# Channel attention and two MLPs on one core: the first group's staging copies, the square sums, the load order and the last store are rearranged

### Which function is being tuned?

```python
qn = q / (np.linalg.norm(q, axis=1, keepdims=True) + 1e-06)   # q, k, v: 1 x 6080 x 256
kn = k / (np.linalg.norm(k, axis=1, keepdims=True) + 1e-06)
s = kn.transpose(0, 2, 1) @ qn / tau                           # 256 x 256
a = softmax(s, axis=-1)                                        # sum + 1e-9
x = (v @ a).reshape(6080, 256)
g = np.maximum(x @ w_in1, 0) ** 2                              # w_in1: 256 x 2048
y = g @ w_out1                                                 # w_out1: 2048 x 256
h = y @ w_in2
g = h * np.clip(h + 3, 0, 6) / 6
out = g @ w_out2
```

### Which lines change?

ScalarE's staging of units (3, 0), (2, 1) and (3, 1) comes after the second snapshot of step 0, the unit that TensorE does inside step 0 is (3, 0) instead of (2, 1), and the rounding of forms and of w_out1 is spread differently over the prologue and the first steps on ScalarE and VectorE. The square sums have one accumulator and five buffers instead of two accumulators and four, with one fold instead of two. The column sums of the squares are taken one score block earlier, and the broadcast of q's norms is one matmul of 256 columns. The first quarter of w_in1 is loaded ahead of the first input block. The last half store is issued by ScalarE.

```diff
-    NORM_AT, QINV_AT, TRANSPOSE_AT = 4, 9, 14
-    SQUARES = tuple((c, r) for c in (1, 2) for r in (0, 2)) + (None,) + tuple((c, r) for c in range(3, LAST) for r in (0, 2)) + ((LAST, 0), (LAST, 2))
-    FOLD_4 = SQUARES.index((9, 0))
-    FOLD_2 = SQUARES.index((LAST, 2))
+    NORM_AT, QINV_AT, TRANSPOSE_AT = 3, 8, 14
+    SQUARES = ((0, 2),) + tuple((c, r) for c in (1, 2) for r in (0, 2)) + (None,) + tuple((c, r) for c in range(3, LAST) for r in (0, 2)) + ((LAST, 0), (LAST, 2))
     PAIRED = 3
     WARM = 8
-    AW_FIRST = ((0, 0), (1, 0), None, (2, 0), (0, 1), (1, 1), (3, 0), (3, 1))
-    AW_INSIDE = (2, 1)
+    AW_FIRST = ((0, 0), (1, 0), None, (2, 0), (0, 1), (1, 1), (3, 1), (2, 1))
+    AW_INSIDE = (3, 0)
...
-    FIRST_FORMS = {n: 2 + n for n in range(6)}
-    FIRST_WO_HI = {0: (0, 1), 1: (2, 3), 2: (4, 5), 3: (6, 7)}
-    FIRST_WO_LO = {0: (0,), 1: (1,), 2: (2, 3), 3: (4, 5), 4: (6, 7)}
-    FORMS_AT = {41 + g: STEPS + g for g in range(STEPS)}
-    WO_AT = {42 + g: STEPS + g for g in range(STEPS)}
+    FORMS_AT = {**{n: 2 + n for n in range(2, 6)}, **{41 + g: STEPS + g for g in range(STEPS)}}
+    WO_AT = {2: (3,), 3: (4, 5), 4: (6, 7), **{42 + g: (STEPS + g,) for g in range(STEPS)}}
...
-            sq = [early[:, a * W:a * W + CHUNK].rearrange("p (s r c) -> p s r c", s=2, r=GROUP) for a in (76, 58)]
-            sq = [buf[:, i] for buf in sq for i in range(2)]
-            ssum = early[:, 62 * W:66 * W].rearrange("p (s r c) -> p s r c", s=2, r=GROUP)
+            sq = [early[:, a * W:(a + 2) * W].rearrange("p (r c) -> p r c", c=C) for a in (76, 78, 58, 60, 64)]
+            ssum = early[:, 62 * W:64 * W].rearrange("p (s r c) -> p s r c", s=2, r=2)
...
+                if b == 1:
+                    load_x(0)
...
-            for i in range(2):
-                sp.wait_ge(out_ready, 4 * (SPANS - 1) + 3 + i)
-                cols = slice(i * w // 2, (i + 1) * w // 2)
-                sp.dma_start(outT[P:C, at + i * w // 2:at + (i + 1) * w // 2], out_t[:, 1, cols]).then_inc(out_stored, 16)
+            sp.wait_ge(out_ready, 4 * (SPANS - 1) + 3)
+            sp.dma_start(outT[P:C, at:at + w // 2], out_t[:, 1, 0:w // 2]).then_inc(out_stored, 16)
...
-            for i in range(GROUP // 2):
-                rows = slice(2 * i, 2 * i + 2)
-                act.wait_ge(pair_loaded[0][i], 32)
-                nc.scalar.activation(ssum[:, :, rows], chunks[0][:, :, rows], ACT.Square).then_inc(sums_begun, 1)
+            act.wait_ge(pair_loaded[0][0], 32)
+            nc.scalar.activation(ssum, chunks[0][:, :, 0:2], ACT.Square).then_inc(sums_begun, 1)
             for i, item in enumerate(SQUARES):
-                wait(act, square_added, i - 3)
-                to = sq[i % 4]
+                wait(act, square_added, i - len(sq) + 1)
+                to = sq[i % len(sq)]
...
             round_wi1(0)
+            act.wait_ge(scored, 1)
+            nc.scalar.activation(raw[:, 0, :], score_ps[0], ACT.Copy).then_inc(raw_ready, 1)
             round_x(0, B11)
             round_x(0, B21)
-            act.wait_ge(scored, 1)
-            nc.scalar.activation(raw[:, 0, :], score_ps[0], ACT.Copy).then_inc(raw_ready, 1)
             act.wait_ge(normsq_ready, 1)
             nc.scalar.activation(root[:, :], normsq_ps, ACT.Sqrt).then_inc(root_ready, 1)
+            nc.scalar.activation(table_t[:, 1:2], table_t[:, 1:2], ACT.Exp)
+            round_x(0, T1)
             round_wi1(1)
-            nc.scalar.activation(table_t[:, 1:2], table_t[:, 1:2], ACT.Exp)
             round_wi1(2)
             softmax_exp(0)
             copy_eT(0)
+            round_wi1(3)
             act.wait_ge(scored, 2)
             nc.scalar.activation(raw[:, 1, :], score_ps[1], ACT.Copy).then_inc(raw_ready, 1)
-            round_x(0, T1)
+            softmax_exp(1)
+            stage_aw(0, 0)
             round_x(0, T2)
+            copy_eT(1)
             round_x(0, T3)
-            softmax_exp(1)
-            copy_eT(1)
-            round_wi1(3)
-            stage_aw(0, 0)
             stage_aw(1, 0)
-            stage_aw(0, 1)
-            stage_aw(2, 0)
-            round_forms(0)
-            round_forms(1)
-            stage_aw(1, 1)
             round_x(0, B22)
             round_x(0, T4)
+            stage_aw(0, 1)
+            round_wo(0)
+            round_forms(0)
+            stage_aw(2, 0)
+            stage_aw(1, 1)
+            round_wo(1)
 
             X_AT = {0: (B11,), 1: (B21, T1), 2: (T2,), 3: (T3, B22), 4: (T4,)}
             X_FIRST = {6: (B11, B21, T1), 7: (T2, T3, B22, T4)}
@@ -499,10 +491,8 @@
                 w_prev = half((n - 1) // STEPS) if n else w
                 second = n >= HALF_N
                 snap1(n, w)
-                for i in FIRST_WO_HI.get(n, ()):
-                    round_wo(i)
                 if n == 0:
-                    stage_aw(3, 0)
+                    round_forms(1)
                 if n > 0:
                     if n - 1 < HALF_N:
                         square(n - 1, K21, w_prev)
@@ -511,12 +501,16 @@
                     relu(n, K11, w)
                 snap5(n, w)
                 round_g(n, K11, w)
+                snap2(n, w)
                 if n == 0:
+                    stage_aw(3, 0)
                     stage_aw(2, 1)
-                    stage_aw(3, 1)
-                snap2(n, w)
-                if n in WO_AT:
-                    round_wo(WO_AT[n])
+                if n == 1:
+                    round_wo(2)
+                    round_forms(2)
+                    round_forms(3)
+                for i in WO_AT.get(n, ()):
+                    round_wo(i)
...
                     relu(n, K22, w)
+                    if n == 0:
+                        stage_aw(3, 1)
                     square(n, K22, w)
-                    if n > 0 and n in FIRST_FORMS:
-                        round_forms(FIRST_FORMS[n])
...
+            at = base(SPANS - 1)
+            act.wait_ge(out_ready, 4 * SPANS)
+            act.dma_start(outT[P:C, at + w // 2:at + w], out_t[:, 1, w // 2:w]).then_inc(out_stored, 16)
...
-            dve.wait_ge(sums_begun, 2)
+            dve.wait_ge(sums_begun, 1)
             for i, item in enumerate(SQUARES):
-                if i == FOLD_4:
-                    dve.wait_ge(square_added, i)
-                    nc.vector.tensor_tensor(ssum[:, :, 0:2], ssum[:, :, 0:2], ssum[:, :, 2:4], ALU.add).then_inc(sums_folded, 1)
+                wait(dve, square_added, i)
+                src = sq[i % len(sq)]
+                if item == (LAST, 2):
+                    nc.vector.tensor_tensor(ssum[:, :, 0], ssum[:, :, 0], ssum[:, :, 1], ALU.add).then_inc(sums_folded, 1)
                     dve.wait_ge(sums_folded, 1)
-                if i == FOLD_2:
-                    dve.wait_ge(square_added, i)
-                    nc.vector.tensor_tensor(ssum[:, :, 0], ssum[:, :, 0], ssum[:, :, 1], ALU.add).then_inc(sums_folded, 1)
-                    dve.wait_ge(sums_folded, 2)
                 dve.wait_ge(squared, i + 1)
                 if item is None:
-                    acc, src = ssum[0:REST, :, 0], sq[i % 4][0:REST, 0:2]
+                    acc, src = ssum[0:REST, :, 0], src[0:REST, 0:2]
                 elif item == (LAST, 2):
-                    acc, src = ssum[:, :, 0], sq[i % 4][:, 0:2]
-                else:
-                    r = item[1] if i < FOLD_4 else 0
-                    acc, src = ssum[:, :, r:r + 2], sq[i % 4].rearrange("p (s r) c -> p s r c", s=2)
-                wait(dve, square_added, i if i >= FOLD_4 or None in SQUARES[max(i - 1, 0):i + 1] else i - 1)
+                    acc, src = ssum[:, :, 0], src[:, 0:2]
+                else:
+                    acc, src = ssum, src.rearrange("p (s r) c -> p s r c", s=2)
                 nc.vector.tensor_tensor(acc, acc, src, ALU.add).then_inc(square_added, 1)
...
             rest_x(0, B11)
             softmax_max(0)
+            rest_wi1(1)
             add_x(0, T3)
-            rest_wi1(1)
+            rest_wi1(2)
+            rest_eT(0)
             softmax_inv(0)
-            rest_eT(0)
+            softmax_max(1)
+            rest_x(0, B21)
             add_x(0, T2)
-            softmax_max(1)
-            rest_wi1(2)
+            rest_x(0, T1)
             softmax_inv(1)
-            rest_x(0, B21)
-            rest_x(0, T1)
+            add_x(0, T4)
             rest_eT(1)
+            rest_x(0, T2)
             rest_wi1(3)
-            add_x(0, T4)
             sum_forms(0)
+            rest_x(0, T3)
+            rest_x(0, B22)
+            rest_forms(0)
+            rest_x(0, T4)
             sum_forms(1)
-            rest_x(0, T2)
-            rest_forms(0)
-            rest_forms(1)
-            sum_forms(2)
-
+
+            X_BEFORE = 3
...
                 add11(n, w)
-                if n == 0:
-                    rest_x(0, T3)
                 if n > HALF_N:
                     rest_g(n - 1, K12, w_prev)
                 gate(n, K11, w)
                 if n == 0:
-                    rest_x(0, B22)
```

(55 more changed lines are left out.)

### What does the profiler show before the change?

One profiled execution on the slowest core, in us unless ns is written; L12 is line 12 of the kernel. 1 busy time (PEld: TensorE's weight loads), 2 busy tenths in 40 slices (PEclk: granted clock), 3 DMA queues, 4 the chain that ended last, 5 costly groups with the idle time before them and its releaser, 6 DMA issues.

```text
span 1045.0 us, 13693 instructions
## 1 busy us (share of the span) xinstructions
PE 1037.0 (99%) x4592; PEld 861.1 (82%) x4592; DVE 784.1 (75%) x1238; ACT 726.5 (70%) x1278; POOL 0.9 (0%) x8
## 2 busy tenths in 40 slices
PE   9999999999999999999999999999999999999998
PEld 8878888888888888888887888888888888888887
DVE  5988877667667666758988877877877877876765
ACT  6788687767667667768878667667757666665654
POOL 0000000000000000000000000000000000000000
PEclk9999999999999999999999999999999999999999
DMA  9910020101101101101231101011011010000101
GB/s 352 327 40 1 1 73 9 41 1 41 41 1 41 38 1 41 61 1 51 61 100 50 32 10 41 1 41 41 1 41 41 1 38 17 25 1 1 41 1 39
DMA packets 21862, 46.63 MB, mean 45 GB/s; under 512 B 1824, under 2 KB 11040, under 8 KB 21792
## 3 DMA queue, kind: packets, MB, share of 16 engines
q1 hardware_dynamic: 21504, 45.23, 12.2%
q10 hardware_dynamic: 288, 0.52, 0.1%
HBM read 33.29 MB, written 12.45 MB: 44 GB/s over the span
## 4 chain that ended last, share of the span: by engine, by line
PE 92%; DVE 2%; ACT 2%; DMA 2%; SPq 1%; issue 1%; ACTq 0%; DVEq 0%
PE sums L937 16%; PE sums L938 16%; PE sums L939 16%; PE bank_x L912 8%; PE bank_x L913 8%; PE bank_x L914 8%; PE bank_y L913 4%; PE bank_y L912 4%; PE bank_y L914 4%; PE bank_z L912 2%; PE bank_z L914 2%; PE bank_z L913 2%; DMA early<-q 2%; SPq L223 1%; DVE early L713 1%
## 5 line engine op out<-in xcount | busy, mean ns | idle before, releaser
L689 DVE SCALAR_TENSOR_TENSOR g_lo<-work,g_hi 128x512 fp32r<-128x512 f32 (+1 forms) x384 | 261.6, 682 | 51.9 <-ACT g_hi L425 45.8
L937 PE MATMUL sums<-g_hi,wo_hi 128*128 128x512 f32 (+1 forms) x768 | 297.8, 388 | 0.0
L938 PE MATMUL sums<-g_lo,wo_hi 128*128 128x512 f32 (+1 forms) x768 | 297.7, 388 | 0.0
L939 PE MATMUL sums<-g_hi,wo_lo 128*128 128x512 f32 (+1 forms) x768 | 297.6, 388 | 0.0
L414 ACT ACTIVATE work<-work 128x512 f32<-128x512 f32 (+1 forms) x192 | 120.5, 628 | 236.7 <-DVE work L665 190.2
L425 ACT ACTIVATE g_hi<-work 128x512 fp32r<-128x512 f32 (+1 forms) x384 | 235.6, 625 | 24.9 <-DVE work L683 13.0
L937 PEld LDWEIGHTS sums<-g_hi,wo_hi 128*128 128x128 f32 x768 | 144.2, 188 | 29.7 <-DVE g_lo L689 0.5
L939 PEld LDWEIGHTS sums<-g_hi,wo_lo 128*128 128x128 f32 x768 | 144.2, 188 | 28.7
L938 PEld LDWEIGHTS sums<-g_lo,wo_hi 128*128 128x128 f32 x768 | 144.2, 188 | 28.6
L665 DVE TENSOR_TENSOR work<-bank_x,work 128x512 f32<-128x512 f32 (+1 forms) x96 | 65.7, 684 | 91.6 <-PE bank_x L914 54.4
L683 DVE SCALAR_TENSOR_TENSOR work<-work 128x512 f32<-128x512 f32 (+1 forms) x144 | 98.3, 683 | 10.4 <-ACT work L414 0.9
(11 more groups left out here) (146 smaller groups left out, 1355.7 us busy)
## 6 DMA issues: line engine op xcount, KB each, us to landing
work<-vT SPq DMA_DIRECT2D x5, 1024.0 KB, 5.1
yT<-work SPq DMA_DIRECT2D x10, 512.0 KB, 2.9
work<-yT SPq DMA_DIRECT2D x5, 1024.0 KB, 5.3
outT<-work SPq DMA_DIRECT2D x10, 512.0 KB, 2.6
early<-k SPq DMA_DIRECT2D x8, 512.0 KB, 12.5
early<-q SPq DMA_DIRECT2D x8, 512.0 KB, 14.3
work<-w_in SPq DMA_DIRECT2D x4, 512.0 KB, 11.5
early<-w_out SPq DMA_DIRECT2D x4, 512.0 KB, 11.5
```

Source lines behind the costliest of these rows:

```text
L689: nc.vector.scalar_tensor_tensor(out=g_lo[:, kk, 0:w], in0=gate_t[:, kk, 0:w], scalar=(1.0 if n < HALF_N else 1.0 / 6.0), in1=g_hi[:, kk, ...
L937: nc.tensor.matmul(out, w_hi, a_hi, start=first, stop=False)
L938: nc.tensor.matmul(out, w_hi, a_lo, start=False, stop=False)
L939: ins = nc.tensor.matmul(out, w_lo, a_hi, start=False, stop=final)
```

### How fast was the old version?

| | |
|---|---|
| time, median of 3 | 1047.57 us (1046.57 to 1048.17) |
| time of the profiled execution | 1046.84 us |
| its span | 1045.0 us |
| TensorE busy | 1037.0 us (99%), 4592 matmuls |
| VectorE busy | 784.1 us (75%) |
| ScalarE busy | 726.5 us (70%) |
| share of the chain that ended last | PE 92%, DVE 2%, ACT 2%, DMA 2% |

### Did it help?

Faster: a run takes 0.55% less time than it did.

The changed kernel takes 1041.36 us (median of 4 runs, 1040.33 to 1042.25) against 1047.24 us: a ratio of 0.9945 with a 95% interval of 0.993 to 0.996, some 5.9 us. The forecast had the direction, and its 1043.9 us lies 2.5 us too high, outside its range.

What follows compares the result with a forecast made beforehand. TensorE was taken to set the pace almost everywhere, busy 99% of the span. The terms -3.8 + 0.5 - 0.3 - 0.1 = -3.7 us gave 1043.9 us, range 1042.3 to 1046.3.

Steps and rivals of the forecast that it cites:

- TensorE's pause in step 0: First main-loop step, before the line 912 product: the 2.21 us wait for the second snapshot shrinks to at most some tenths.
- the slow clock behind it: After the first step's pause: granted clock 0.60 over four microseconds costs about 1.6 us, which comes back.
- the prologue: Before the loop: the single accumulator drops a 1.23 us fold; TensorE's weight load waits 0.48 us; counted 0.3 us gain.
- the load order and the store: Early quarter of w_in1 and last store from ScalarE: they touch engines with slack or the last few tenths; 0.1 us gain.
- new waits in steps 1 and 2: Copies and VectorE pieces moved behind the first step's snapshot press on the next two steps: 0.5 us lost.
- the six moved copies add up to 2.4 us: First main-loop step: six copies at about 0.4 us each go behind the second snapshot, some 2.4 us, just the wait's length.

### Why the direction was right and the size was not

The forecast added up 2.2 us for TensorE's pause in step 0, 1.6 us for the slow clock behind it, 0.3 us for the prologue and 0.1 us for the load order and the store, and took off 0.5 us for new waits in steps 1 and 2: 3.7 us, against some 5.9 measured.

**The main cause.** In the first two steps of the loop ScalarE set the pace: TensorE needs two snapshots of every step from it, and other work stood ahead of them in ScalarE's program. The change puts that work behind the snapshots: the copies of partial products in step 0, and the rounding of one form and two blocks of w_out1 in step 1. With four of the copies alone put back ahead of the snapshot the changed kernel took 1043.77 us instead of 1041.14, 2.6 us more, with a pause of 2.20 us; with the rounding alone put back it took 1043.13 us, 2.0 us more, with pauses of 1.0 and 0.7 us. None of these twelve executions (1042.44 us at the least) is as fast as the slowest of the changed kernel's nine (1042.25 us). The other two parts are not clear of the noise: the prologue and the store alone in the kernel before gave 0.6 us by the medians, and splitting VectorE's pieces of the next span around the sum that TensorE needs gave some 0.8 us in single traces. Together the four are 6.0 us, against a measured 6.0 (1047.17 - 1041.14). That agreement is partly luck: up to 0.4 us of the rounding's 2.0 was a wait for VectorE that the kernel before does not have, and the rest of the new order on VectorE and ScalarE in steps 0 to 3 was not tried by itself.

The Trainium skill, "TensorE: Matmul & The Clock Gate", section "Architectural detail", says that ScalarE's and VectorE's queues are strictly in order. The traces agree: with four copies put back ahead of the snapshot, ScalarE sat idle for 0.66 us until the unit that the copies waited for ended at 63.7 us, though TensorE had finished what the snapshot reads at 62.3 us, and the snapshot came at 65.19 us, behind the copies.

**Right: the pause of step 0.** The forecast read from the trace that a pause of 2.21 us before the third sum of step 0, the one that needs the second snapshot, came from copies ahead of the snapshot, and gave it back in full. Four of them put back ahead of it in the changed kernel bring a pause of 2.20 us and cost 2.6. That the six moved copies add up to 2.4 us, close to the pause, was chance: in the pause of the kernel before stand four copies (from 64.34 us, just after TensorE finished the unit that they copy) and the snapshot itself (0.61 us); the other two were done by 63.3 us, before it began. Faster copies would have shortened the pause. That only another order removes it is argued from these rows, not tried.

**Wrong: 1.6 us for the clock.** The forecast took the granted clock of 0.60 over four microseconds behind the pause as a loss that would come back. Hardly any of it did. In 32 executions of the kernel before, the mean granted clock was 0.998 or 0.999 in 18, whose median time is 1047.14 us, and 1.000 in 14, whose median is 1047.19 us. The traces say how much a fall can cost: from the third sum of step 0 to that of step 1, TensorE took 10.21 us in the kernel before, with the fall (66.45 to 76.66), 10.08 us in the kernel before with the new prologue and store, also with a fall (65.64 to 75.72), and 9.80 us with the four copies moved out of the way, at a clock of 1.00 (64.77 to 74.57): 0.3 to 0.4 us by these three traces, not 1.6. The reason stands in the trace of the kernel before. ScalarE is busy for 7.90 of the 8.00 us from 68.61 to 76.61, up to the end of step 1's second snapshot, so it set the pace of that step, and a faster TensorE would only have waited longer: at a clock of 1.00, with the four copies moved, it waited 0.70 us for that snapshot, where the trace with the fallen clock has 0.15 us. The last rows of that stretch in the kernel before:

```profile
72.78 1.15 ACT L373 ACTIVATE wo_hi<-early 128x512 fp32r<-128x512 f32 x2
...
76.02 0.59 ACT L397 ACTIVATE work<-bank_x 128x512 f32<-128x512 f32 x1
...
76.66 0.50 PE L912 MATMUL bank_x<-even_hi,fa_hi 128*128 128x512 f32 x1 [0.15 <-ACT work L397]
```

The Trainium skill, "TensorE: Matmul & The Clock Gate", section "What's actually happening", says that the activity of TensorE is judged in windows that run freely and do not start with the kernel. That would make the same pause fall differently from one execution to the next, as the 18 and 14 executions do; no run here tests it.

**Wrong in sign: 0.5 us lost in the next two steps.** This is the step that failed. The forecast assumed that what left step 0 would press on steps 1 and 2. But the change also took 2.1 us of rounding away from the front of step 1's snapshots; undone alone, this costs 2.0 us. This is the term that put the forecast outside its range: -0.5 expected, about +2.0 measured, while the clock's 1.6 us, counted and not there, hid part of the miss. The wait of 0.15 us at step 1's second snapshot did not show what the rounding cost, since the fallen clock hid the rest; that ScalarE was busy for 7.90 of the 8.00 us up to that snapshot's end did show that its work there set the pace.

**Too small: the prologue, 0.3 us.** The fold's 1.23 us left the chain of additions, which ended at 42.07 us and now ends at 40.50, and TensorE no longer waits for it. The gain of 0.6 us by the medians (0.5 to 1.5 us at step 0 in the traces that have these parts) is of the forecast's order, though by its 95% interval it could also be nothing. Nothing of it is the last store: from the start of ScalarE's last copies to the end of the span it is 3.1 us in both kernels.

**Not in the sum: the next span's pieces.** The forecast did not price the split of six VectorE pieces around the sum in step 7. Undone alone, it costs a wait of 0.48 us and some 0.8 us of the lead that the changed kernel gains around that step, in one trace; the one time, 1042.03 us, is within the changed kernel's spread.

### What carries over to other kernels?

Where an engine works through its program in order, look at what stands ahead of each result that the bottleneck waits for, in each of the steps that carry one-time work, and not only in the one with the longest pause. An engine that is busy without a gap up to such a result sets the pace there, even where the bottleneck's wait for it is short: here ScalarE was busy for 7.90 of 8.00 us ahead of a wait of 0.15 us, and 2.1 us of its work moved behind the result gave up to 2.0 us. After a pause, ask what would set the pace of the next step if TensorE ran at full clock: a slow stretch whose neighbour is bound by another engine hides a wait, and little of its time comes back. A copy that waits for a product which the bottleneck makes just before it needs the copying engine is a chain, and another order breaks it.

### What did the runs show of the hardware?

The clock's fall did not follow from the pause alone: after 2.21 us it was 0.60 and 0.62 between 66 and 70 us in two traces (0.50 from 67 to 70 us in the first, the lower of its two levels), and after 2.20 us in another it stayed at 1.00. Of 32 executions of the kernel before 18 show a mean below 1.000, but only one of the seven executions of the kernel in whose trace the pause is 2.20 us. The changed kernel, in whose two traces no matmul waits in this stretch, has a mean of 1.00 in all nine executions.

A transfer of one block of w_out2 at the change of the two MLPs landed late enough in one of two traces of the changed kernel to hold ScalarE for 0.88 us and TensorE for 1.01 us, about half of the 1.9 us between the fastest and the slowest of its first four executions. The same transfer held ScalarE for 0.59 and 1.19 us in the traces of two other kernels here, and not at all in the other five traces.
